# Mixture-of-experts stage: 26 expert slots instead of 31, left-over rows in two groups of four 32-row jobs in column quarters of TensorE

**Profiler page.** The page is one execution under the profiler, slowest core; times in us unless marked ns, Lnnn a source line. Parts: engine busy times, 40 slices in busy tenths (PEclk is TensorE's granted clock), DMA queues, the critical chain, the costliest instruction groups (busy, mean ns, idle before and its releaser), DMA issues.

```text
span 761.4 us, 13308 instructions
## 1 busy us (share of the span) xinstructions
PE 754.0 (99%) x4216; PEld 624.5 (82%) x4217; DVE 507.8 (67%) x911; ACT 283.1 (37%) x621; POOL 312.7 (41%) x333
## 2 busy tenths in 40 slices
PE   8999999999999999999999999999999999999998
PEld 6888878888888888888888888888888888888886
DVE  6889975454454545455444545479998888887877
ACT  7998622303004021040031200356554555454443
POOL 6898739583817519156092918521110020000000
PEclk9999999999999999999999999999999999999999
DMA  6897526472614506226063624010110110010001
GB/s 181 287 325 234 155 56 210 144 241 84 227 63 145 166 33 230 87 97 206 28 212 106 208 84 125 28 56 28 42 43 0 56 56 1 0 56 1 0 1 55
DMA packets 50002, 82.96 MB, mean 109 GB/s; under 512 B 18400, under 2 KB 22880, under 8 KB 49952
## 3 DMA queue, kind: packets, MB, share of 16 engines
q1 hardware_dynamic: 31920, 33.93, 13.4%
q10 hardware_dynamic: 13600, 33.96, 13.3%
q0 software_dynamic: 4432, 14.43, 6.5%
HBM read 66.05 MB, written 16.26 MB: 108 GB/s over the span
## 4 chain that ended last, share of the span: by engine, by line
PE 97%; DVE 1%; ACT 1%; DMA 0%; issue 0%; ACTq 0%; DVEq 0%
PE bank L1556 22%; PE bank L1538 22%; PE bank L1617 17%; PE bank L1639 11%; PE bank L1644 6%; PE bank L1415 4%; PE bank L1522 4%; PE bank L1382 3%; PE bank L1396 2%; PE bank L1515 2%; PE bank L1427 2%; PE bank L1609 1%; PE bank L1491 1%; ACT probs L724 0%; PE bank L1545 0%; DMA q_in<-in_q 0%
## 5 line engine op out<-in xcount | busy, mean ns | idle before, releaser
L619 POOL TENSOR_TENSOR wgt<-stage,wgt 128x1024 f32 (+1 forms) x64 | 151.3, 2406 | 99.6 <-ACT wgt L814 99.6
L1556 PE MATMUL bank<-wgt,hT 128*128 (+1 forms) x744 | 185.6, 398 | 0.0
L1538 PE MATMUL bank<-wgt,xT 128*128 (+1 forms) x732 | 179.6, 394 | 0.0
L1538 PEld LDWEIGHTS bank<-wgt,xT 128*128 128x128 f32 x732 | 135.1, 188 | 26.7
L1556 PEld LDWEIGHTS bank<-wgt,hT 128*128 128x128 f32 x744 | 135.2, 188 | 25.6
L814 ACT ACTIVATE wgt<-stage 128x1024 f32 (+1 forms) x64 | 61.7, 1046 | 253.6 <-PE bank L1556 251.0
L1617 PE MATMUL bank<-x2T,wgt 128*128 128x512 f32 (+1 forms) x588 | 138.2, 385 | 0.0
L1617 PEld LDWEIGHTS bank<-x2T,wgt 128*128 128x128 f32 x588 | 108.7, 188 | 22.2 <-issue 0.2
L1639 PE MATMUL bank<-wgt,gT 128*128 128x512 f32 x384 | 97.2, 392 | 0.0
L1639 PEld LDWEIGHTS bank<-wgt,gT 128*128 128x128 f32 x384 | 71.3, 188 | 14.9 <-issue 0.3
L1236 DVE TENSOR_SCALAR h<-bank 128x512 f32<-128x512 f32 x62 | 42.8, 691 | 60.0 <-PE bank L1538 59.8
(11 more groups left out here) (192 smaller groups left out, 997.3 us busy)
## 6 DMA issues: line engine op xcount, KB each, us to landing
stage<-in_moe_w ACTq DMA_DIRECT2D x48, 512.0 KB, 3.3
stage<-in_moe_w SPq DMA_DIRECT2D x16, 512.0 KB, 5.7
y_dram<-y_sb SPq DMA_DIRECT2D x31, 256.0 KB, 2.2
stage<-in_moe_w_in ACTq DMA_DIRECT2D x8, 512.0 KB, 4.4
stage<-in_moe_w_out ACTq DMA_DIRECT2D x8, 512.0 KB, 4.1
v_in<-in_v SPq DMA_DIRECT2D x8, 384.0 KB
out<-o_sb SPq DMA_DIRECT2D x11, 256.0 KB, 2.6
k_in<-in_k SPq DMA_DIRECT2D x7, 396.0 KB, 5.6
```

Of the source, the lines that this page charges most:

```text
L619: nc.gpsimd.tensor_tensor(cols(parity, 1, u * UNIT, UNIT), stage[:, u, :], cols(parity, 0, u * UNIT, UNIT).bitcast(fp32), ALU.subtract).th ...
L1538: ins = T.matmul(HA[half][:], xT[:, a, c, :], cols(par, b, c * F + half * 512, 512), start=c == 0 and n == 0, stop=c == NC - 1 and n == 2)
L1556: ins = T.matmul(YB[kk % 2][:], hT[:, a, c, :], cols(par, b, NC * UNIT + c * DM, DM), start=c == 0 and n == 0, stop=c == F // P - 1 and n ...
```

**Starting point.**

| what | value |
|---|---|
| device time, median of 3 | 763.35 us (763.26 to 763.36) |
| the profiled execution: its span | 761.4 us (its own device time is not listed apart from the three above) |
| TensorE busy | 754.0 us, 99% of the span |
| VectorE / ScalarE / GpSimd busy | 507.8 / 283.1 / 312.7 us |
| DMA | 82.96 MB, mean 109 GB/s, highest slice 325 GB/s |
| chain of waits that ended last | TensorE 97% |
| granted TensorE clock | full in all slices |

**Computes.**

```python
# q, k, v: 2 batches x 8 heads x 768 x 64; attention gives x: [1536, 512]
logits = x @ w_gate + log1p(exp(x @ w_noise)) * noise          # [1536, 8]
top2   = argpartition(-logits, 2, axis=1)[:, :2]; top2_w = softmax over the two
for e in range(8):                                             # w1: [8, 512, 1024], w2: [8, 1024, 512]
    for k in range(2):
        mask = top2[:, k] == e
        h = maximum(x[mask] @ w1[e], 0)
        out[mask] += top2_w[mask, k, None] * (h @ w2[e])
h = out @ w_in                                                 # w_in: [512, 2048], w_out: [2048, 512]
y = (h * tanh(softplus(h))) @ w_out
```

**Patch.** 31 slots become 26. Each expert first gets as many slots as it has full 128-row blocks (two experts get at least one), and slots that are then free go to the experts with the largest remainders. Rows that still find no slot are cut into parts of 32 rows, at most eight of them, in two groups of four. The four parts of a group can belong to four experts; each takes one column quarter of TensorE. A group takes eight visits, one behind each of eight slots: 128 rows x 512 columns of fp32 weights, two such pieces for each of the four parts (2 MB in all), are loaded straight from the inputs into one buffer and used unrounded. The slot loops are now written out, the tables are computed by more small VectorE operations, row gathers have three buffers instead of four, the stored rows have one buffer instead of two, and the index products of the slots move into slot 0. The gates' weights of the first 512 tokens are applied by ScalarE instead of GpSimd. The gather of those tokens now waits for the last slot that holds one of them, and for the left-over rows.

```diff
-    SLOTS = (2 * N + E * (P - 1)) // P
+    SLOTS = 26
+    GIVEN = 2
+    GROUPS = 2
+    QUARTER = P // 4
+    JOBS = 4 * GROUPS
+    VISITS = 8 * GROUPS
+    VISIT_AT = [4, 5, 6, 7, 9, 10, 11, 12, 14, 15, 16, 17, 19, 20, 21, 22]
+    VISIT_IN = {t: v for v, t in enumerate(VISIT_AT)}
+    LEFT_GATHER_AT = {VISIT_AT[8 * g] if g else 3: g for g in range(GROUPS)}
-    XG = 4
+    XG = 3
+    raw = slot.tensor("raw", [P, 4, 2, 512], fp32)
+    def visit_kind(v):
+        g, k = v // 8, v % 8
+        return g, k // 4, k % 4 // 2, k % 2
+    def raw_part(v, ex):
+        g, half, lower, pair = visit_kind(v)
+        rows = slice((4 * half if lower else 0) * P + 2 * pair * P, (4 * half if lower else 0) * P + 2 * (pair + 1) * P)
+        if lower:
+            return w2[ds(ex, 1), rows, :].rearrange("a (c p) n -> p (a c) n", p=P)
+        return w1[ds(ex, 1), rows, half * 512:(half + 1) * 512].rearrange("a (c p) n -> p (a c) n", p=P)
...
# SyncE
+            def load_raw(v):
+                g = v // 8
+                for n in range(4):
...
+                    sp.dma_start(raw[:, n], raw_part(v, of_job[n])).then_inc(left_loaded, 16)
             for t in range(SLOTS):
...
                 sp.wait_ge(y_ready, t + 1)
-                sp.dma_start(y_dram[t * P:(t + 1) * P, :], y_sb[t % 2][:]).then_inc(y_stored[t % 2], 16)
+                sp.dma_start(y_dram[t * P:(t + 1) * P, :], y_sb[:]).then_inc(y_stored, 16)
+                if t == 2:
+                    sp.wait_ge(due_ready, 1)
+                    sp.wait_ge(left_routed, 1)
+                    load_raw(0)
+                if t in VISIT_IN and VISIT_IN[t] + 1 < VISITS:
+                    sp.wait_ge(left_used, 4 * (VISIT_IN[t] + 1))
+                    load_raw(VISIT_IN[t] + 1)
...
# GpSimd, behind the slots
+            input_remainders(0, INPUT_EARLY)                    # 5 of the 8 units of w_in
             pool.wait_ge(due_ready, 1)
-            due = [pool.value_load(y_due[0:1, i:i + 1], min_val=16, max_val=16 * ((SLOTS + 1) // 2)) for i in range(2)]
-            pool.wait_ge(y_stored[0], due[0])
+            due = pool.value_load(y_due[0:1, 0:1], min_val=16, max_val=16 * SLOTS)
+            pool.wait_ge(y_stored, due)
             pool.sem_inc(gathers_begun, 1)
-            pool.wait_ge(y_stored[1], due[1])
+            pool.wait_ge(left_stored, 16 * GROUPS)
             pool.sem_inc(gathers_begun, 1)
             for j in range(GT):
                 gather_pair(j)
+            input_remainders(INPUT_EARLY, UNITS)
             for j in range(GT):
-                combine_first(j)
+                add_first(j)
...
# TensorE
+            def left_visit(v):
+                g, half, lower, pair = visit_kind(v)
...
+                pe.wait_ge(left_loaded, 64 * (v + 1))
+                to, turned = (bank[6], left_hT) if lower else (bank[7], left_xT)
+                for n in range(2):
+                    c = 2 * pair + n
+                    first = c == 0 and (half == 0 or not lower)
+                    last = c == 3 and (half == 1 or not lower)
+                    for q in range(4):
+                        at = slice(q * QUARTER, (q + 1) * QUARTER)
+                        ins = T.matmul(to[at], turned[:, c, at], raw[:, q, n], start=first, stop=last)
+                        if n == 1:
+                            ins.then_inc(left_used, 1)
...
+                if t == 1:
+                    left_index_passes()                         # 24 products for the indices of the left-over rows
                 up(1, 0, 2)
                 turn_h(t, 0)
                 up(1, 2, NC).then_inc(up_done, 1)
...
+                if t in VISIT_IN:
+                    left_turn(VISIT_IN[t])                      # 4 transposes in visits 0, 2, 6 of a group
...
-                down(6 if first else 4, 8).then_inc(slot_done, 1)
+                down(6 if t == 0 else 4, 8).then_inc(slot_done, 1)
+                if t in VISIT_IN:
+                    left_visit(VISIT_IN[t])
```

More of the change, by code:

```diff
@@ L12, in wait, with leftover_jobs @@
     eng.wait_ge(sem, value)
[L15 to L24, removed]
+def leftover_jobs(pairs, experts, full, given, rows):
+    per = P // rows
+    worst = 0
+    for empty in range(given + 1):
+        m = experts - empty
+        parts = (pairs + (rows - 1) * m) // rows
+        for whole in range(parts // per + 1):
+            over = min(parts - per * whole, (per - 1) * m)
+            free = full - empty - whole
+            left = sorted((over + i) // m for i in range(m))[:m - min(max(free, 0), m)]
+            worst = max(worst, sum(left) + per * max(-free, 0))
+    return worst
 def attention_moe_mish(nc, shape, q, k, v, v_sinks, gates, noise, w1, w2, w_in, w_out, out, n_sink, window):
@@ L641, in _ @@
             pool.wait_ge(first_routed, 1)
-            gather(0, 0)
+            gather(0)
             pool.wait_ge(spare_read, 16)
@@ new lines, in left_index, with left_begin @@
+            def left_index():
+                dve.wait_ge(left_folded, 4)
+                V.tensor_copy(left_idx[:], LEFT_FOLD).then_inc(left_routed, 1)
+            def left_begin(v):
+                g, half, lower, pair = visit_kind(v)
+                if pair == 1 and not lower:
+                    dve.wait_ge(left_used, 4 * (v + 1))
+                    wait(dve, left_h_turned, 2 * g + half)
+                    V.tensor_scalar(left_h[:], bank[7][:], 0.0, None, ALU.max).then_inc(left_h_ready, 1)
+                if pair == 1 and lower and half == 1:
+                    dve.wait_ge(left_used, 4 * (v + 1))
+                    V.tensor_copy(left_y[:], bank[6][:]).then_inc(left_y_ready, 1)
@@ new lines, in left_middle @@
+            def left_middle(v):
+                g, half, lower, pair = visit_kind(v)
+                turned = bank[7][:].rearrange("p (c s) -> p c s", c=4)
+                if v % 8 == 0:
+                    dve.wait_ge(left_x_turned, g + 1)
+                    wait(dve, left_stored, 16 * g)
+                    V.tensor_copy(left_xT[:], turned).then_inc(left_xT_ready, 1)
+                if pair == 0 and lower:
+                    dve.wait_ge(left_h_turned, 2 * g + half + 1)
+                    wait(dve, left_used, 4 * (v - 4) + 8)
+                    V.tensor_copy(left_hT[:], turned).then_inc(left_hT_ready, 1)
@@ L1233, in dve_slot @@
+            for t in range(SLOTS):
+                if t - 1 in VISIT_IN:
+                    left_begin(VISIT_IN[t - 1])
                 for half in range(2):
@@ L1523, in turn_h, with index_passes, left_index_passes @@
                 ins.then_inc(h_transposed, 1)
-            def pe_slot(t, kk):
-                if isinstance(t, int) and t == 0:
+            def index_passes(first, last):
+                for m in range(first, last):
+                    ins = T.matmul(INDEX, row_hot[m // NT][:, :, m % NT], slot_hot[:, :, m], start=m == 0, stop=m == 2 * NT - 1)
+                return ins
+            def left_index_passes():
+                pe.wait_ge(left_hots_ready, 1)
+                for m in range(2 * NT):
+                    ins = T.matmul(LEFT_ROWS, row_hot[m // NT][:, :, m % NT], left_hot[:, :, m], start=m == 0, stop=m == 2 * NT - 1)
+                ins.then_inc(left_summed, 1)
@@ new lines, in left_turn @@
+            def left_turn(v):
+                g, half, lower, pair = visit_kind(v)
+                if v % 8 == 0:
+                    pe.wait_ge(left_gathered, 16 * (g + 1))
+                    wait(pe, left_hT_ready, 2 * g)
+                    if g == 0:
+                        pe.wait_ge(left_routed, 1)
+                    for c in range(NC):
+                        ins = T.transpose(bank[7][:, c * P:(c + 1) * P], left_x[:, c * P:(c + 1) * P], ident[:])
+                    ins.then_inc(left_x_turned, 1)
+                if pair == 0 and lower:
+                    pe.wait_ge(left_h_ready, 2 * g + half + 1)
+                    for c in range(4):
+                        ins = T.transpose(bank[7][:, c * P:(c + 1) * P], left_h[:, c * P:(c + 1) * P], ident[:])
+                    ins.then_inc(left_h_turned, 1)
```

444 lines of the change are left out of this document (306 added, 138 removed).

**Estimate beforehand.** TensorE was taken to set the time in the slots, at full clock. 763.4 - 61.4 + 28 + 3.6 + 3 + 3 + 8 + 2 + 3 = 753 us, forecast as 751 because small costs may be hidden, between 738 and 773.

**Effect.** Run time went up by 1.3%.

The changed kernel takes 773.85 us (median of 4, 770.32 to 775.81) against 763.31 us: 1.3% slower, with a ratio of 1.013 (95% interval 1.0115 to 1.0145). Chance alone does not make that difference.

What follows compares the result with a forecast made beforehand.

Steps and rivals of the forecast that it cites:

- the end: After the last slots: gathers, w_in remainders and GpSimd additions get tight once unused slots vanish, costing 3 us.
- the start: Before and around slot 0: longer routing costs 2 us; index products of left-over rows with the fold about 3 us.
- five slots fewer: In TensorE's slot path: taking away five slots, 12.29 us apart, removes 61.4 us.
- sixteen visits, with their starts: On TensorE in the slots: 16 visits of 1.76 us take 28 us, draining the array at their starts 3 us.
- six turns of the left-over rows: On TensorE: 24 added transposes at 0.15 us each cost 3.6 us.
- waits for raw weights: In some visits TensorE waits for raw weights, 8 us in all.
- The quarters overlap: In a visit, four column quarters overlap as attention's two halves do: eight products take 1.76 us; an extrapolation.
- The way to the other side: In the visits, quarters overlap only in twos: 56 us instead of 28, time about 780 us; slower overall had chance 0.21.
- Raw loads collide with the refill: In weight-loading slots: raw loads at 170 GB/s and 233 GB/s already moved don't fit within about 310 GB/s; 8 us.

**Why the prediction was wrong.**

**The main cause.** The kernel took 773.85 us where 751 were forecast and 763.31 were measured before. The change removes 61 us of slots and adds 37 us of work on TensorE in slots, which would be a gain. Waits took it back, and the step of the forecast that failed is their price. It put 16 us on the three places where they arose (8, 5 and 3) and nothing on TensorE's clock. They cost 35 us: 18 in the slots with late raw weights, 11 in the first slots (3.7 of them work, as a later kernel shows) and 6 at the end. Behind most of these waits TensorE's clock fell to 1.2 GHz. The mean granted clock went from 1.000 to 0.984 of full speed, some 10 us of lost work that are part of the 35. With most of these waits gone the same change is a gain: with the refill of the staging buffer spread, the visits moved, the last two of GpSimd's first four remainders of w_out given to VectorE, and the start put in another order, the kernel took 750.65 us against 763.14 for the kernel before the change.

The account, copy to copy of the stored rows, beside what was forecast:

| term | forecast, us | measured, us | from |
|---|---|---|---|
| five slots fewer | -61.4 | -61.4 | 5 x 12.29 |
| sixteen visits, with their starts | +31 | +34 | 16 x (14.41 - 12.29) |
| six turns of the left-over rows | +3.6 | +2.6 | 6 x (14.85 - 14.41) |
| the start: index products of the left-over rows and the small products that fold their result into quarters (3), longer routing (2) | +5 | +11.2 | second copy at 144.4 instead of 133.8 us, slot 2 0.6 us longer |
| waits for raw weights | +8 | +17.9 | four slots of 18.64, 16.61, 22.29 (14.85 undisturbed) and 18.41 us |
| the end | +3 | +6.1 | last copy to end 277.4 instead of 271.3 us |
| sum | -10.8 | +10.4 | spans: 771.7 - 761.4 = 10.3 |

The forecast of 751 us was 2 us below its own sum of 753, for costs that might be hidden.

**The quarters overlap (right).** The forecast took from the two column halves of the attention stage that four quarters would also run side by side, 1.76 us for the eight products of a visit. The visit's sixteen instructions span 1.92 us, and the slot grows by 2.12. The way to the other side that was named, quarters that overlap only in twos, did not happen. It was to give about 780 us, and that 773.85 lies near is chance. The Trainium skill, "TensorEngine Tiling (Array Packing)", section "Theoretical Speedup", gives up to four times for 32 columns. The trace agrees: one after the other the eight products would take an estimated 7.0 us (0.88 each, by the 0.22 us per 128 columns of the attention stage), 3.7 times the 1.92 us.

**Raw loads collide with the refill (mechanism right, size wrong).** The forecast saw that 170 GB/s for raw weights and the refill would not fit, and put 8 us on it. It cost 18. With all raw loads but the first left out, the kernel took 756.2 us, 17.7 less. With the refill of the staging buffer merely spread over three slots it took 765.3, 8.6 less. The ceiling was not what failed: 310 GB/s were assumed, and full slots moved 341 to 365. What failed is that the forecast looked at rates and not at when the transfers land. In the trace the refill, the raw load and three row gathers that GpSimd had held back behind its remainders (issued at 428.1, 429.4 and 430.8 us in one case) fall into the same 14 us. A raw load, issued no later than elsewhere, then lands 13.0 to 15.2 us after its issue and not after 6.3 to 10.4. And a wait was priced as its own length, while 11.7 us of waiting cost 17.9.

**A pause can be paid twice (missed).** No term stood for the clock, as it was full throughout the kernel before, where TensorE hardly ever waited. Behind a wait of 4.66 us the granted clock was 0.50, and a visit took 3.64 us instead of 1.92. Waits of 2.52 and 2.33 us were followed by visits of 3.59 and 2.93 us, one of 2.16 us by a visit of 1.92. The Trainium skill, "TensorE: Matmul & The Clock Gate", section "What's actually happening", names 1.2 GHz as the level for an idle engine; this case's windows agree, with 0.50 of 2.4 GHz behind the waits.

**The start (sized wrong, other mechanism).** The forecast put 2 us on longer routing before slot 0 and 3 on the products that find the left-over rows, as work in a row. The start cost 11.2 us. The work itself is as small as forecast: in the best start 3.7 us were left of it. The other 7.5 us came from new tables being computed while GpSimd forms remainders of weights: an operation on eight columns took 7.96 us, TensorE waited 6.0 us for what follows from it, and the clock fell. In a kernel of its own, small elementwise VectorE operations from SBUF to SBUF took 2.3 us instead of 0.2 while GpSimd worked, and those with an operand in PSUM took 0.2. Taking these holds away showed what lay behind: the row gather for slot 3 is issued behind GpSimd's remainders, with three buffers instead of four (a wait of 4.9 us when the remainders were later still). With the tables moved out of GpSimd's way and these gathers issued earlier the kernel took 764.6 us, 9.2 less than the changed kernel.

**The end (right place, other mechanism, half the size).** The forecast expected GpSimd to be short of time once the unused last slots are gone, and put 3 us on it. It cost 6. GpSimd was indeed late, yet the rows for the dense stage were just in time. What slid was its row of remainders of w_out, from 5.1 us ahead of the last copy to 1.3 us behind it. There it lay over the first block of the dense stage and held VectorE's clamp for 5.4 us, and TensorE waited 3.8 us. With two of them given to VectorE and nothing else changed the kernel took 768.9 us, 4.9 less.

**What stays open.** The holds of 7.96 and 5.41 us last over several GpSimd operations, while in the kernel of its own none outlasted one. With the visits' products cut to 8 columns, TensorE stood still for about 0.7 us behind most of them, and no releaser of it is in the profile. Why the clock fell behind some waits of 2 to 3 us and not behind others is open too. The waits for raw weights that a better order leaves (5.1 us in the best kernel) were not followed further.

**What to carry to other kernels.**

When a tuned kernel has one engine busy without a gap, allow for each new wait to cost more than its length, and ask of each new transfer in which slot it lands, not what the mean rate is. Before small table work is moved beside another engine's long row of operations, look where its operands lie: elementwise operations with an operand in PSUM went through, those with all operands in SBUF did not. Expect a cure for one wait to uncover the next: at the start partial edits gave 1.7 to 3.9 us, most of it within the noise, and the whole one 9.2.

**What the runs showed of the hardware that was not expected.**

- A VectorE operation from SBUF to SBUF (elementwise difference, clamp, copy) of 128x64 took 2.31 to 2.34 us while GpSimd's remainders of 128x1024 ran, and 0.20 to 0.23 us in a gap between them; a sum along a row took 0.22 us in both, and so did a difference with an operand in PSUM (0.22 to 0.23 us).
- The gap that lets it in need be no longer than a semaphore wait between two GpSimd operations: with one there, all six kinds tried took 0.20 to 0.23 us.
- The DMA engines moved 341 to 365 GB/s over four slots of 14 us at a share of about 1.0. Over shorter stretches of the same trace it was more: 378 GB/s from 137 to 150 us and 400 GB/s from 371 to 381 us. The Trainium skill, "DMA: Bandwidth & Descriptors", section "Specifications", names about 358 GB/s as the limit of one core at HBM. The four slots lie within 5% of it, but the shorter stretches lie 6 and 12% above, so on this trace it was no ceiling.
- Behind TensorE's waits of 2.3, 2.5, 3.8, 4.7 and 6.0 us the granted clock stood at 0.50 for a stretch, but it stayed at 1.00 behind one of 2.2 us, and in two other kernels behind waits of 2.6 and 3.0 us. In the profiled execution (749.21 us) of the kernel that took 750.65 us, whose longest wait in the slots was 1.8 us, its mean over the span was 1.000.
